# Transposing the normalised tiles of MLP blocks 1 to 5 by DMA, in two-byte halves, in place of TensorE

**Profile.** The page is one execution under the profiler, slowest core; times in us unless marked ns, Lnnn a source line. Parts: engine busy times, 40 slices in busy tenths (PEclk is TensorE's granted clock), DMA queues, the critical chain, the costliest instruction groups (busy, mean ns, idle before and its releaser), DMA issues.

```text
span 1048.2 us, 17402 instructions
## 1 busy us (share of the span) xinstructions
PE 1037.7 (99%) x6265; PEld 960.0 (92%) x6265; DVE 671.4 (64%) x1153; ACT 528.8 (50%) x958; POOL 382.6 (37%) x368
## 2 busy tenths in 40 slices
PE   8999999999999999999999999999999999999998
PEld 8999999999979989989989999899899899899897
DVE  5675776788966568566585556855567554674443
ACT  5776566576543436434454445444455445544341
POOL 4622433244354245143351343422443422631210
PEclk9999999999999999999999999999999999999999
DMA  5233122210132212212112122222214122132201
GB/s 144 66 89 88 36 69 46 58 47 13 56 123 64 80 43 79 76 46 81 61 61 81 61 62 61 81 61 81 58 60 145 43 79 79 48 135 82 61 1 61
DMA packets 68675, 72.48 MB, mean 69 GB/s; under 512 B 24304, under 2 KB 49136, under 8 KB 68592
## 3 DMA queue, kind: packets, MB, share of 16 engines
q1 hardware_dynamic: 68272, 71.03, 22.9%
q10 hardware_dynamic: 320, 0.33, 0.1%
HBM read 66.10 MB, written 4.72 MB: 68 GB/s over the span
## 4 chain that ended last, share of the span: by engine, by line
PE 94%; DVE 2%; POOL 1%; issue 1%; DMA 1%; ACT 1%; SPq 1%; DVEq 0%; POOLq 0%; ACTq 0%
PE bank L1137 37%; PE bank L1114 33%; PE bank L384 6%; PE bank L370 6%; PE bank L332 4%; PE bank L353 3%; PE bank L615 2%; PE bank L1073 2%; PE bank L635 1%; PE bank L326 1%; DMA rawqk<-qkT 1%; DVE amax_q L434 0%; ACT w1op L1316 0%; PE bank L315 0%; DVE hid L1393 0%
## 5 line engine op out<-in xcount | busy, mean ns | idle before, releaser
L1137 PE MATMUL bank<-w2op,hid 128*128 128x512 f32 x1728 | 426.0, 391 | 0.0
L1137 PEld LDWEIGHTS bank<-w2op,hid 128*128 128x128 f32 x1728 | 321.9, 188 | 56.4 <-issue 0.3
L1114 PE MATMUL bank<-x_T,w1op 128*128 128x384 f32 x1152 | 208.7, 336 | 0.0
L1114 PEld LDWEIGHTS bank<-x_T,w1op 128*128 128x128 f32 x1152 | 201.8, 188 | 3.8
L1285 POOL TENSOR_TENSOR w_sums<-st_w 128x256 f32<-128x256 f32 x48 | 42.9, 895 | 410.7 <-DVE w1op L1321 405.5
L1114 PE MATMUL bank<-x_B,w1op 128*128 128x384 f32 x864 | 176.5, 339 | 1.2 <-DVE first_s L1363 0.8
L1114 PEld LDWEIGHTS bank<-x_B,w1op 128*128 128x128 f32 x864 | 152.0, 188 | 10.6 <-issue 1.8
L1393 DVE SCALAR_TENSOR_TENSOR hid<-part_s,hid 128x384 fp32r<-128x384 f32 x141 | 105.7, 776 | 37.3 <-ACT hid L1389 37.2
L1334 DVE TENSOR_TENSOR w2op<-st_w,w2op 128x1024 fp32r<-128x1024 f32 x48 | 65.6, 1367 | 84.5 <-ACT w2op L1330 84.5
L1389 ACT ACTIVATE hid<-part_s 128x384 fp32r<-128x384 f32 x141 | 73.4, 525 | 31.3 <-DVE part_s L1363 31.0
L408 POOL TENSOR_TENSOR qk_lo<-rawqk,qk_hi 128x640 fp32r<-128x640 f32 x28 | 42.8, 1550 | 121.9 <-ACT qk_hi L402 121.9
(11 more groups left out here) (175 smaller groups left out, 1597.3 us busy)
## 6 DMA issues: line engine op xcount, KB each, us to landing
st_w<-w1a SPq DMA_DIRECT2D x24, 512.0 KB, 3.4
st_w<-w2a SPq DMA_DIRECT2D x24, 512.0 KB, 3.7
st_w<-w1b SPq DMA_DIRECT2D x24, 512.0 KB, 3.4
st_w<-w2b SPq DMA_DIRECT2D x24, 512.0 KB, 3.7
v<-v SPq DMA_DIRECT2D x16, 256.0 KB, 3.1
out<-xall SPq DMA_DIRECT2D x16, 256.0 KB, 2.1
rawqk<-qkT SPq DMA_DIRECT2D x14, 288.0 KB, 4.1
rawqk<-qkT SPq DMA_DIRECT2D x14, 256.0 KB, 3.6
```

The lines of the kernel that those rows point to most:

```text
L1114: last = nc.tensor.matmul(dst, w1op[g % 2][:, a, W1OP.index(w), c, :], xop[x][:, b, c, :], start=name in ("M2", "M1", "M7") and k_ == 0, s ...
L1137: last = nc.tensor.matmul(acc[t0 + t][:, :], hid[name, g % 2][:, x, P * t:P * (t + 1)], w2op[g % 2][:, y, j, :], start=first and k_ == 0, ...
```

**Starting point.**

| what | before |
|---|---|
| time, median of 3 runs | 1049.81 us (1049.58 to 1049.93) |
| profiled execution | 1050.14 us, span 1048.2 us |
| TensorE matmul busy | 1037.7 us, 99% |
| VectorE / ScalarE / GpSimd busy | 671.4 (64%) / 528.8 (50%) / 382.6 us (37%) |
| granted TensorE clock | 1.00 |
| DMA | mean 69 GB/s; 512 KB weight loads land in 3.4 to 3.7 us (median) |
| chain of waits, share by engine | TensorE 94%, VectorE 2%, all others 1% or less |
| transposes of `pe_xT` (L1073), all six blocks | 144 matmuls |
| those of them after 410 us (all in blocks 1 to 5), busy | 96 matmuls, 14.4 us |
| ScalarE: 128x512 PSUM to `xraw` (L1202) | 588 ns |
| ScalarE: 128x1024 cast (L1330) | 1058 ns |

**Computes.**

```python
def _attn_ref(q, k, v, w_phi):
...
    num = np.einsum('bhsf,bhfd->bhsd', q_p, kv)
    den = np.einsum('bhsf,bhf->bhs', q_p, z)[..., None] + 1e-06
    return (num / den).astype(np.float32)

def _moe_ref(x, w_ch1, w_ch2):
...
    u = x + mixed                      # mixed: real part of a 2-D FFT of x
    un = (u - mu) / np.sqrt(var + 1e-06)
    ch = np.maximum(un @ w_ch1, 0.0) @ w_ch2
    return (u + ch).astype(np.float32)

def _moe2_ref(x, g_ln, w_ch1, w_ch2):
...
    xn = (x - mu) / np.sqrt(var + 1e-06) * g_ln
    ch = np.maximum(xn @ w_ch1, 0.0) @ w_ch2
    return (x + ch).astype(np.float32)
```

**Change tried.** For blocks 1 to 5 each normalised tile (128x512 float32) is copied by ScalarE into two 128x512 arrays of two-byte halves, the low and the high half of each word (`act_halves`). SyncE issues two DMA transposes on them, between its loads of `w1` and `w2` (`sp_xT`). ScalarE copies the two results back together into `xraw` with a stride of two halves (`act_join`), and from block 3 on multiplies by the gain in place, in four more instructions. The halves lie where the second normalised tile lay, so `dve_xn` has one buffer for these blocks. A tile is normalised one iteration earlier than before; the halves are made at the head of an iteration and joined ahead of the last hidden block "12" of the same iteration. The row sums of GpSimd and the statistics of VectorE keep their iterations or move by part of one. Block 0 keeps TensorE's transposes; its calls only lose an argument (not shown). The DMA moves 2 x 128 KB in and out for each of 30 tiles.

```diff
-    assert o <= ARENA
+    MLP_END = o
     o = HOLE
     st2[1], o = at("st_w2_1", [P, 2, DM], F32, o)
     w2op[1], o = at("w2op1", [P, 2, 2, DM], F32R, o)
     hid["12", 1], o = at("hid12_1", [P, 2, TOK], F32R, o)
+    xT_low, o = at("xT_low_halves", [P, DM // 2], F32, o)
     assert o <= SMALL
+    xT_high, o = at("xT_high_halves", [P, DM // 2], F32, MLP_END)
+    halves = xn[1][:, :].bitcast(U16)
+    xT_halves = [a[:, :].bitcast(U16).rearrange("p (c s) -> p c s", c=DC) for a in (xT_low, xT_high)]
...
-    def tr_bank(i, k):
-        return DB[k % 2] if i == 0 else bkX
-
-
-
-    def pe_xT(pe, i, k):
-
-        n = BT * i + k
-        pe.wait_ge(xn_done, n + 1)
-        if i == 0:
-            if k < 2:
-                out_taken(pe, XT_BATCH, ("S0", "C0")[k])
-            else:
-                pe.wait_ge(xt_cp, k - 1)
-        else:
-            g = FP_ * (i - 1) + TR0 + k
-            pe.wait_ge(h_hi, 4 * g)
-            pe.wait_ge(h_lo, 4 * g)
+    def pe_xT(pe, k):
+
+        pe.wait_ge(xn_done, k + 1)
+        if k < 2:
+            out_taken(pe, XT_BATCH, ("S0", "C0")[k])
+        else:
+            pe.wait_ge(xt_cp, k - 1)
         for c in range(DC):
-            last = nc.tensor.transpose(tr_bank(i, k)[:, P * c:P * (c + 1)], xn[k % 2][:, P * c:P * (c + 1)],
+            last = nc.tensor.transpose(DB[k % 2][:, P * c:P * (c + 1)], xn[k % 2][:, P * c:P * (c + 1)],
                                        ident[:, :])
         last.then_inc(xt_ps, 1)
 
...
             if g:
                 pe.wait_ge(h_hi, 4 * g)
                 pe.wait_ge(h_lo, 4 * g)
-            if tr_tile(g) is not None:
-                pe.wait_ge(xt_cp, BT * (i + 1) + tr_tile(g) + 1)
...
-    def tr_tile(g):
+    def next_tile(g):
 
         i, n = blk(g)
-        return n - TR0 if i < 2 * NB - 1 and TR0 <= n < TR0 + BT else None
+        return n - 1 if i < 2 * NB - 1 and 1 <= n <= BT else None
...
     def pe_mlp(pe):
         for g in range(1, NP + 1):
             if g < NP:
-                if tr_tile(g) is not None:
-                    pe_xT(pe, blk(g)[0] + 1, tr_tile(g))
                 pe_product(pe, g, "M2")
...
-    def act_xT(act, i, k):
+    def act_xT(act, k):
 
         t = ORDER[k]
-        act.wait_ge(xt_ps, BT * i + k + 1)
+        act.wait_ge(xt_ps, k + 1)
+        nc.scalar.copy(xraw[:, :, P * t:P * (t + 1)], DB[k % 2][:, :].rearrange("p (c s) -> p c s", c=DC))\
+            .then_inc(xt_cp, 1)
+
+    def act_halves(act, i, k):
+
+        act.wait_ge(xn_done, BT * i + k + 1)
+        need(act, s_xT, 32 * (BT * (i - 1) + k))
+        nc.scalar.copy(halves.rearrange("p (two d) -> p two d", two=2),
+                       xn[0][:, :].bitcast(U16).rearrange("p (d two) -> p two d", two=2)).then_inc(s_half, 1)
+
+    def sp_xT(sp, i, k):
+
+        sp.wait_ge(s_half, BT * (i - 1) + k + 1)
+        sp.wait_ge(xt_cp, BT * i + k)
+        for h in range(2):
+            sp.dma_start_transpose(xT_halves[h], halves[:, DM * h:DM * (h + 1)]).then_inc(s_xT, 16)
+
+    def act_join(act, i, k):
+
+        t = ORDER[k]
+        act.wait_ge(s_xT, 32 * (BT * (i - 1) + k + 1))
         if k == 0:
             need(act, x_lo_b, 3 * (i - 1))
             if i == 1:
...
             need(act, x_sum, 12 * i)
             if i == NB:
                 act.wait_ge(s_gain, 16)
-        src, dst = tr_bank(i, k), xraw[:, :, P * t:P * (t + 1)]
+        dst = xraw[:, :, :].bitcast(U16)[:, :, 2 * P * t:2 * P * (t + 1)].rearrange("p c (s two) -> p two c s", two=2)
+        for h in range(2):
+            last = nc.scalar.copy(dst[:, h, :, :], xT_halves[h])
         if i < NB:
-            last = nc.scalar.copy(dst, src[:, :].rearrange("p (c s) -> p c s", c=DC))
-        else:
-            for c in range(DC):
-                last = nc.scalar.activation(dst[:, c, :], src[:, P * c:P * (c + 1)], ACT.Copy, scale=gcol[:, c:c + 1])
+            last.then_inc(xt_cp, 1)
+            return
+        last.then_inc(s_join, 1)
+        act.wait_ge(s_join, BT * (i - NB) + k + 1)
+        for c in range(DC):
+            x = xraw[:, c, P * t:P * (t + 1)]
+            last = nc.scalar.activation(x, x, ACT.Copy, scale=gcol[:, c:c + 1])
         last.then_inc(xt_cp, 1)
...
     def dve_xn(dve, i, k):
-        need(dve, xt_ps, BT * i + k - 1)
+        if i:
+            dve.wait_ge(xt_ps, BT)
+            need(dve, s_half, BT * (i - 1) + k)
+        else:
+            need(dve, xt_ps, k - 1)
         t = ORDER[k]
-        nc.vector.tensor_scalar(xn[k % 2][:, :], utile(i, t), mv[:, i % 2, t, 0:1], rstd[:, i % 2, t:t + 1],
+        nc.vector.tensor_scalar(xn[0 if i else k % 2][:, :], utile(i, t), mv[:, i % 2, t, 0:1], rstd[:, i % 2, t:t + 1],
                                 ALU.subtract, ALU.mult).then_inc(xn_done, 1)
...
         for g in range(1, NP):
             i, n = blk(g)
             nxt = i < 2 * NB - 1
-            if tr_tile(g) is not None:
-                act_xT(act, i + 1, tr_tile(g))
             if g > 1:
                 act_w2_hi(act, g)
+            if g == 2:
+                act_join(act, 1, 0)
+            if next_tile(g) is not None and g > 1:
+                act_halves(act, i + 1, next_tile(g))
...
             act_hid(act, g, "22")
             act_hid(act, g, "21")
-            act_hid(act, g, "12")
             if n == 0 and nxt:
                 act_std(act, i + 1)
+            if g == 1:
+                act_halves(act, 1, 0)
+            elif next_tile(g) is not None:
+                act_join(act, i + 1, next_tile(g))
+            act_hid(act, g, "12")
...
-            if n == 1 and nxt:
-                dve_ln_rstd(dve, i + 1)
+            if g == 1:
+                dve_ln_rstd(dve, 1)
+                dve_xn(dve, 1, 0)
...
             dve_hid_lo(dve, g, "22")
             dve_hid_lo(dve, g, "21")
-            if nxt and 0 <= n - TR0 + 1 < BT:
-                dve_xn(dve, i + 1, n - TR0 + 1)
+            if nxt and 1 <= n < BT:
+                dve_xn(dve, i + 1, n)
...
             dve_hid_lo(dve, g, "12")
-            if n >= TR0 and i + 2 < 2 * NB:
-                dve_ln_stats(dve, i + 2, range(n - TR0, n - TR0 + 1))
+            if n == 0 and nxt:
+                dve_ln_rstd(dve, i + 1)
+                dve_xn(dve, i + 1, 0)
+            if n >= FP_ - BT and i + 2 < 2 * NB:
+                dve_ln_stats(dve, i + 2, range(n - FP_ + BT, n - FP_ + BT + 1))
...
-            if nxt and tr_tile(g) in (1, 3, 5):
-                pool_x_sums(pool, i + 1, tr_tile(g) // 2)
+            if next_tile(g) in (1, 3, 5):
+                pool_x_sums(pool, i + 1, next_tile(g) // 2)
...
             for g in range(3, NP):
                 sp_w1(sp, g)
+                if g == 4:
+                    sp_xT(sp, 1, 0)
+                if next_tile(g - 2) is not None and g > 3:
+                    sp_xT(sp, blk(g - 2)[0] + 1, next_tile(g - 2))
                 sp_w2(sp, g)
                 if g in (FP_ * (NB + 1) + 2, FP_ * (NB + 2) + 2):
```

More of the change, by code:

```diff
@@ L7 @@
 F32R = mybir.dt.float32r
+U16 = mybir.dt.uint16
 ACT = mybir.ActivationFunctionType
@@ L40 @@
 KH = DC // 2
-TR0 = 2
 WARM = 26
@@ L265, in program @@
                                                    sem("ln_rstd"), sem("ln_done"))
+    s_half, s_xT, s_join = sem("xn_halves_apart"), sem("xT_halves_loaded"), sem("xT_halves_joined")
     xt_ps, xt_cp, x_sum = sem("x_transposed"), sem("xT_copied"), sem("x_sums_done")
@@ L842, in pe_slot @@
         if g == XT_SLOT:
-            pe_xT(pe, 0, 0)
-            pe_xT(pe, 0, 1)
+            pe_xT(pe, 0)
+            pe_xT(pe, 1)
         pe_transpose(pe, l, 1)
@@ L853, in pe_slot @@
         if g == XT_SLOT:
-            pe_xT(pe, 0, 2)
-            pe_xT(pe, 0, 3)
+            pe_xT(pe, 2)
+            pe_xT(pe, 3)
         pe_transpose(pe, l, 3)
@@ L863, in pe_slot @@
         if g == XT_SLOT:
-            pe_xT(pe, 0, 4)
-            pe_xT(pe, 0, 5)
+            pe_xT(pe, 4)
+            pe_xT(pe, 5)
         if a_ is not None and a_[1] == 0:
@@ L952, in act_slot @@
         if g == XT_SLOT:
-            act_xT(act, 0, 0)
-            act_xT(act, 0, 1)
+            act_xT(act, 0)
+            act_xT(act, 1)
         if g == PAIRS - 1:
@@ L974, in act_slot @@
         if g == XT_SLOT:
-            act_xT(act, 0, 2)
-            act_xT(act, 0, 3)
+            act_xT(act, 2)
+            act_xT(act, 3)
         if g == PAIRS - 1:
@@ L989, in act_slot @@
         if g == XT_SLOT:
-            act_xT(act, 0, 4)
-            act_xT(act, 0, 5)
+            act_xT(act, 4)
+            act_xT(act, 5)
         act_exp(act, g, "q")
```

**Effect.** The edit saved 0.51% of the run time.

The changed kernel takes 1044.94 us (median of 7 runs, 1042.7 to 1046.72) against 1049.93 us of before in the same runs: ratio 0.9949, 95% interval 0.994 to 0.9959. It is 5.0 us faster, where 13.7 us were forecast, and 4 us above the top of the range. Seven executions, five at a mean granted clock of 0.998 and two at 0.996, took 1042.70 to 1045.69 us and 1046.49 to 1046.72 us.

What follows compares the result with a forecast made beforehand. TensorE, 99% busy at full clock, was taken as the limit in the MLP part. 1049.8 us less 14.1 us for thirty tiles plus 0.4 us for odd waits gave 1036.1 us, range 1034 to 1041 us.

Steps and rivals of the forecast that it cites:

- 30 tiles of transposes off TensorE at 0.47 us each: Second multiplication in the MLP part: chunk to chunk 3.56 us with transposes, 3.09 us without; thirty tiles save 14.1 us.
- the room for the transfers: Block 3: halves done near 692.8 us, hidden block "21" ends at 701.2 us; 8.4 us before ScalarE waits, transfers 4 to 7 us.
- odd waits at block borders: At block borders: 0.4 us given back in all.
- ScalarE's extra work: Per tile on ScalarE: halves 1.1 us, join 1.2 us, gain 1.2 us in blocks 3 to 5; hides unless order delays TensorE.
- some 3 more: Ahead of M1 in block 3: join and block "12" end at 704.8 us, M1 starts at 708.59 us; about 3 us more.
- The slower case of the prediction: Transposing DMAs over 12 us a pair; at 13 us each tile holds M1 about 1.6 us, 1084 us; slower: chance 0.11.

**Why the prediction was wrong.**

**The gain was there, somewhat smaller.** The prediction took 30 tiles of transposes off TensorE at 0.47 us each, 14.1 us, from one pair of distances between chunks of the second multiplication. Those distances have two lengths also without transposes (655.82 to 658.91 us is 3.09 us, the next, to 662.03 us, 3.12 us), and the shorter was taken for the case without; with the longer the same reading gives 0.44 us. By the period of a whole iteration, 15.985 us with transposes and 15.57 us without, a tile is worth 0.415 us, 12.5 us in all. This term was 1.6 us too large.

**The main cause of the shortfall is the first tile of block 1.** The prediction read the room for the transfers, 8.4 us, off an iteration in the middle of block 3 and took it for all 30 tiles, with 0.4 us for odd waits at block borders. That step failed: the first tile alone cost 5.4 us, where 0.4 us stood for all such waits. It has an order of its own: its result is joined at the head of iteration 2, and its two DMA transposes stood on SyncE behind a load of w2 that had itself to wait. ScalarE was idle 6.68 us, TensorE waited 3.58 us for the partial copy behind it, then ran 3.4 us at 1.2 GHz, so that four products took 6.00 us instead of 4.36 us; another 1.2 us went on w2op, whose cast stands behind the first tile's halves. (With this tile left on TensorE that wait was gone; with its halves moved behind the cast it grew to 2.9 us, because VectorE then waited for the shared buffer. So the cause of the 1.2 us is argued, not shown.) Against these the kernel before had a wait of 1.0 us there that is now gone. Over these two iterations the changed kernel took 37.25 us against 32.37 us. With nothing changed but this one pair issued ahead of the load of w2, the kernel took 1039.57 us instead of 1044.94 us: 5.4 us back. The first partial copies say the same: from the first to the last the early issue took 716.95 us and the changed kernel 722.33 us. With only this tile on TensorE again the kernel took 1040.31 us.

**The clock was left out.** No term of the forecast stood for what follows an idle stretch. In the kernel before, holding ScalarE for 7.9 us at this place, with no DMA transpose at all, made TensorE wait 3.67 us and cost 6.5 us: the wait and 6.8 us at half clock. Holding it for 4.95 us cost a wait of 0.71 us, no fall of the clock, and 0.9 us in all, which is not clear of the noise.

**ScalarE's extra work was rightly taken as hidden.** It rose by 64 us, and the iterations are as short as those without any tile. So was the room in the steady iterations: with the pairs of blocks 2 to 5 held back until they landed 10.4 us after the halves (6.7 us and the 3.7 us that a pair takes) the kernel took 1038.28 us, no more than without the hold, as the forecast of 8.4 us and some 3 more had it. Held back by 2.8 us more within the iteration, so that they landed 11.3 us after the halves, they cost some 20 us, 1059.15 us. The slower case of the prediction, a pair so late that every tile holds up product M1, was thus real in kind, but transposing DMAs are not slow here: a 128 KB transpose landed in a median 2.4 us, the plain 128 KB stores of `tails` in 2.4 us. The Trainium skill says in "Advanced Engine Details and Errata", section "X-Bar Transpose (TRN2)", that "TRN2 transpose DMAs are as fast as regular DMAs"; the landings of this trace agree, while SyncE is held 1.25 us by the issue of a transpose and 0.37 to 0.53 us by that of a weight load.

**What is left.** 12.5 us of saving less the 4.88 us and the 0.83 us that the two early tiles should have won make 6.8 us; 5.0 us were measured by the medians, 4.5 us between the profiled executions. In those, 1.5 us of the difference lie in the landing of the last store (the span ends 4.1 us after its issue instead of 2.5 us) and 0.7 us ahead of the first iteration that has a partial copy. The cause of either wasn't found. Executions of the changed kernel differ among themselves by up to 4.0 us.

**What to carry to other kernels.**

When work moves from the limiting engine to a chain over several others, the steady iteration tells the gain, and the first pass through the chain tells the loss: follow the first tile by itself, through the issuing queue too, where a transfer stands behind whatever was put ahead of it and behind what that waits for. Take the cost of pipelined instructions from the period of whole iterations, with and without them, not from printed lengths or one distance. A single idle stretch of TensorE of some 3.6 us cost the stretch and the slower clock behind it, 5.2 to 6.5 us here; and with a buffer that two tiles share, moving one step later moves other engines too.

**What the runs showed of the hardware that was not expected.**

- After similar idle stretches the lower clock lasted differently: 3.4 us after 3.58 us idle in the changed kernel, 6.8 us after 3.67 us idle in the kernel before with ScalarE held. With the first tile's halves moved behind the cast of w2 it was 2.91 us idle and again 6.8 us (windows of 5 us at 0.51 and 0.81). Idle stretches of 0.71 and 1.2 us left the clock at 1.00. Executions of one and the same kernel differ too: of the changed kernel, five had a mean granted clock of 0.998 and two, the longest, 0.996.
- The last stores of an execution took between 2.4 and 4.2 us to land from one kernel's profile to the next, in kernels without any DMA transpose in blocks 1 to 5 too (4.1 us with the transposes done twice on TensorE, 2.5 us in the kernel before). It was looked at in the profiled executions only, and what it depends on is open. Executions of one kernel also differ by some 2 us, but there the clock has a part: with the first tile on TensorE the one of 1038.07 us had a mean granted clock of 1.000, the others, of 1040.23 to 1040.77 us, 0.998 to 0.999. Four executions of the kernel before at 0.998 took 1051.24 to 1052.5 us, those at 1.000 beside them 1049.77 to 1050.78 us.
- 30 pairs of DMA transposes beside two 512 KB weight loads an iteration left those loads at 3.4 to 3.8 us (3.4 to 3.7 us before). With the pairs of blocks 2 to 5 held back, to the third partial copy or to block "21", the loads of w1 landed in 4.5 to 4.6 us instead, without TensorE waiting for them.
